# Another order of loads and of every engine's list in attention and the first block

## What was changed

The lists of all five engines are put in another order for the attention and the first block. In the list of loads, queries and keys of pairs 3, 4 and 5 stand ahead of weight parts and values. TensorE has the scores of pairs 3 and 4 earlier, and one filler matmul of 128x512 (`idle`) less. The sum of `recip` becomes a function of its own (`total`), `first_product` takes the halves one by one, and `pair_forms` the forms one by one. No instruction but the filler is added or removed.

```diff
--- before.py
+++ after.py
@@ -623,21 +623,21 @@
             landed_qk(1)
             load_v(0)
             landed_qk(2)
+            load_qk(3)
             load_a(0, (2, 3))
-            load_qk(3)
             landed_v(0)
+            load_qk(4)
+            landed_qk(3)
             load_v(1)
             landed_a(4)
+            load_qk(5)
+            landed_qk(4)
             load_v(2)
-            landed_qk(3)
-            load_qk(4)
             landed_v(1)
-            load_qk(5)
+            load_v(3)
+            landed_qk(5)
+            load_qk(6)
             landed_v(2)
-            load_v(3)
-            landed_qk(4)
-            load_qk(6)
-            landed_qk(5)
             load_qk(7)
             landed_v(3)
             load_v(4)
@@ -827,22 +827,22 @@
             normalised(2)
             wa_low(0, A11)
             wa_low(0, A12)
+            wa_low(0, S2)
             normalised(3)
-            wa_low(0, S2)
+            normalised(4)
             x_low(0, B11)
-            normalised(4)
             wa_low(0, S3)
-            wa_low(0, A22)
             normalised(5)
             normalised(6)
             x_low(0, B21)
             normalised(7)
+            wa_low(0, A22)
             wa_low(0, S1)
             x_low(0, T3)
             x_low(0, T4)
             x_low(0, T1)
+            wa_low(0, S4)
             x_low(0, B22)
-            wa_low(0, S4)
             wb_low(0, 0)
             wb_low(0, 1)
             wb_low(0, 2)
@@ -967,8 +967,8 @@
                 src = x_blocks(c)[0].get(k, t_form[:, c, k, :, :])
                 nc.scalar.activation(xf_hi[:, c, k, :, :], src, ACT.Copy).then_inc(s_xf_hi, 1)
 
-            def first_product(t):
-                for u in range(2):
+            def first_product(t, units=(0, 1)):
+                for u in units:
                     act.wait_ge(s_m, products(t, M1, u))
                     if t > 0:
                         act.wait_ge(s_u, 6 * (t - 1) + u + 1)
@@ -1110,67 +1110,68 @@
             nc.scalar.activation(warm[:, :], ones[:, 0:1].bitcast(F32), ACT.Exp)
             exps(0)
             exps(1)
+            exps(2)
             pT_copy(0, 0)
             pT_copy(0, 1)
-            wa_high(0, A11)
-            exps(2)
             att_out(0)
             pT_copy(1, 0)
-            pT_copy(1, 1)
+            exps(3)
+            wa_high(0, A11)
             wa_high(0, A12)
             wa_high(0, S2)
             wa_high(0, S3)
-            exps(3)
+            pT_copy(1, 1)
+            exps(4)
+            wa_high(0, A22)
+            pT_copy(2, 0)
             att_out(1)
+            pT_copy(2, 1)
+            wa_high(0, S1)
             x_high(0, B11)
-            pT_copy(2, 0)
-            pT_copy(2, 1)
-            exps(4)
             att_out(2)
             pT_copy(3, 0)
             pT_copy(3, 1)
             exps(5)
             att_out(3)
-            wa_high(0, A22)
+            exps(6)
             pT_copy(4, 0)
+            x_high(0, B21)
+            first_product(0, [0])
             pT_copy(4, 1)
-            exps(6)
-            wa_high(0, S1)
-            x_high(0, B21)
+            pT_copy(5, 0)
+            exps(7)
             att_out(4)
-            pT_copy(5, 0)
             pT_copy(5, 1)
-            exps(7)
+            first_product(0, [1])
             x_high(0, T2)
-            first_product(0)
+            pT_copy(6, 0)
             att_out(5)
-            pT_copy(6, 0)
             x_high(0, T3)
             pT_copy(6, 1)
             x_high(0, T4)
+            att_out(6)
+            pT_copy(7, 0)
             wa_high(0, S4)
-            att_out(6)
             x_high(0, T1)
-            pT_copy(7, 0)
             pT_copy(7, 1)
             x_high(0, B22)
             rectified(0, C11)
+            att_out(7)
             wb_high(0, 0)
             h_high(0, C11)
-            att_out(7)
             wb_high(0, 1)
-            wb_high(0, 2)
+            x_high(1, B11)
             rectified(0, C21)
             squared(0, C21)
             h_high(0, C21)
+            wb_high(0, 2)
+            wb_high(0, 3)
             rectified(0, C22)
             squared(0, C22)
             h_high(0, C22)
-            wb_high(0, 3)
             rectified(0, C12)
             squared(0, C12)
             h_high(0, C12)
-            x_high(1, B11)
             x_high(1, B21)
             x_high(1, T2)
             x_high(1, T3)
@@ -1337,11 +1338,14 @@
                                         smax[:, n % 2, 0:2 * groups(n)].unsqueeze(2).to_broadcast(p_ap.shape),
                                         ALU.subtract).then_inc(s_less, 1)
 
-            def recip(n):
+            def total(n):
                 g = 2 * groups(n)
                 dve.wait_ge(s_exp, n + 1)
                 nc.vector.tensor_reduce(ssum[:, n % 2, 0:g], raw_prob[:, n % PROBS, 0:g, keys_of(n).start:KW + 1],
                                         AX.X, ALU.add).then_inc(s_sum, 1)
+
+            def recip(n):
+                g = 2 * groups(n)
                 dve.wait_ge(s_sum, n + 1)
                 if n > 1:
                     dve.wait_ge(s_prob, n - 1)
@@ -1431,7 +1435,7 @@
                 nc.vector.tensor_tensor(t_form[:, c, T1, pair, :], ps[:, OBANK + 1, 0:HT],
                                         x_blocks(c)[0][B11][:, pair, :], ALU.subtract).then_inc(s_t[c], 1)
 
-            def pair_forms(n):
+            def pair_forms(n, *which):
 
 
                 c, pair = divmod(n, PAIRS)
@@ -1441,7 +1445,7 @@
                     return tile.rearrange("p (m r) -> p m r", r=STRIDE)
 
                 dve.wait_ge(s_att, n + 1)
-                for k in (T2, T3, T4):
+                for k in which:
                     if k == T2:
                         dve.wait_ge(s_t[c], t_done(c, T1))
                         other = by_residue(t_form[:, c, T1, kt, :])
@@ -1680,67 +1684,79 @@
             scores_less(0)
             scores_max(1)
             scores_less(1)
+            total(0)
             recip(0)
+            total(1)
+            scores_max(2)
             recip(1)
-            scores_max(2)
             scores_less(2)
+            total(2)
+            recip(2)
+            scores_max(3)
+            scores_less(3)
             first_sum(S1)
             first_sum(S3)
-            recip(2)
             first_sum(S2)
-            pair_t1(0)
-            scores_max(3)
-            scores_less(3)
-            first_sum(S4)
-            recip(3)
-            pair_t1(1)
             scores_max(4)
             scores_less(4)
+            pair_t1(0)
+            total(3)
+            recip(3)
+            total(4)
+            pair_t1(1)
             scores_max(5)
             recip(4)
+            first_sum(S4)
             scores_less(5)
             scores_max(6)
+            total(5)
             scores_less(6)
             recip(5)
             scores_max(7)
+            total(6)
             recip(6)
             t_forms(0, T2)
             scores_less(7)
+            total(7)
+            recip(7)
             pair_t1(4)
             t_forms(0, T4)
-            recip(7)
             t_forms(0, T3)
             pair_t1(5)
             x_low(0, T2)
-            pair_forms(6)
+            pair_forms(6, T2)
+            pair_forms(6, T3)
             second_sum(0, 0)
+            pair_forms(6, T4)
             c_block(0, C11, 0)
             c_block(0, C11, 1)
             square(0, C11, 0)
+            square(0, C11, 1)
             second_sum(0, 1)
-            square(0, C11, 1)
+            third_sum(0, 0)
+            pair_forms(7, T2)
             h_low(0, C11, 0)
-            third_sum(0, 0)
+            h_low(0, C11, 1)
             third_sum(0, 1)
-            h_low(0, C11, 1)
             c_block(0, C21, 0)
             c_block(0, C21, 1)
-            pair_forms(7)
+            pair_forms(7, T3)
             fourth_sum(0, 0)
+            c_block(0, C22, 0)
+            pair_forms(7, T4)
             h_low(0, C21, 0)
             h_low(0, C21, 1)
-            c_block(0, C22, 0)
             fourth_sum(0, 1)
             c_block(0, C22, 1)
             c_block(0, C12, 0)
+            c_block(0, C12, 1)
             y_tile(0, 0)
             h_low(0, C22, 0)
-            c_block(0, C12, 1)
             h_low(0, C22, 1)
             y_tile(0, 1)
+            y_tile(0, 2)
             h_low(0, C12, 0)
             h_low(0, C12, 1)
-            y_tile(0, 2)
             y_tile(0, 3)
             y_tile(0, 4)
             y_tile(0, 5)
@@ -2215,40 +2231,40 @@
             scores(0)
             scores(1)
             scores(2, idle=5)
-            prob_transposes(0, 0, idle=5)
+            prob_transposes(0, 0, idle=4)
             prob_transposes(0, 1)
+            scores(3)
+            outputs(0)
             prob_transposes(1, 0)
-            outputs(0)
             prob_transposes(1, 1)
-            scores(3)
-            outputs(1)
+            scores(4)
             prob_transposes(2, 0)
             prob_transposes(2, 1)
```

(14 more changed lines are left out.)

## The computation

```python
scores = np.where(masks[None], scale * np.matmul(q, k.transpose(0, 1, 3, 2)), -1e9)
attn = np.exp(scores - np.max(scores, axis=-1, keepdims=True))
attn = attn / (np.sum(attn, axis=-1, keepdims=True) + 1e-09)
x = np.matmul(attn, v)                       # (2, 8, 576, 64) -> (1152, 512)
h = np.maximum(x @ w_in, 0.0)                # 512 -> 2048
x = h * h @ w_out                            # 2048 -> 512
for e in range(4):                           # experts of 1024
    out += p[:, e:e + 1] * (np.maximum(x @ w1[e], 0.0) @ w2[e])
```

## Baseline

| what | value |
|---|---|
| time, median of 3 runs | 607.88 us (607.62 to 610.39) |
| the profiled execution's own time | 607.38 us |
| its span | 605.6 us |
| TensorE matmuls (PE) | 592.1 us busy, 98% of the span |
| VectorE (DVE) | 479.7 us, 79% |
| ScalarE (ACT) | 353.1 us, 58% |
| GpSimd (POOL) | 225.6 us, 37% |
| chain that ended last | PE 88%, DVE 6%, DMA 3% |

### Profiler output for the unedited kernel

How to read it: one execution, slowest core, us unless ns; L and a number is a source line. 1 busy time by engine, 2 the same in 40 slices (tenths; PEclk the granted TensorE clock), 3 DMA queues, 4 the chain that set the end, 5 groups by cost and what they waited for, 6 DMA issues and landing times.

```text
span 605.6 us, 12792 instructions
## 1 busy us (share of the span) xinstructions
PE 592.1 (98%) x4858; PEld 583.1 (96%) x4858; DVE 479.7 (79%) x814; ACT 353.1 (58%) x675; POOL 225.6 (37%) x181
## 2 busy tenths in 40 slices
PE   8899999999999989999999999999999999999996
PEld 6799999999999989999999999999999999999996
DVE  6787595746837898959987987987987987987795
ACT  2688373514523754466575676676676666667544
POOL 5697944550560746363203303303303303302000
PEclk9999999999999999999999999999999999999999
DMA  7853020220310211001102202202202202100005
GB/s 259 271 189 139 2 71 2 72 69 2 110 70 2 71 69 70 1 29 63 63 28 71 70 2 90 71 19 70 71 1 90 70 21 71 70 1 2 1 0 158
DMA packets 17500, 39.39 MB, mean 65 GB/s; under 512 B 2720, under 2 KB 2976, under 8 KB 17440
## 3 DMA queue, kind: packets, MB, share of 16 engines
q1 hardware_dynamic: 17360, 38.43, 18.8%
q10 hardware_dynamic: 80, 0.15, 0.1%
HBM read 36.19 MB, written 2.38 MB: 64 GB/s over the span
## 4 chain that ended last, share of the span: by engine, by line
PE 88%; DVE 6%; DMA 3%; issue 1%; SPq 1%; ACT 1%; ACTq 0%; DVEq 0%
PE ps L2039 29%; PE ps L2041 28%; PE ps L2040 28%; DMA k_buf<-in_k 3%; DVE fc_lo L1596 1%; PE ps L2027 1%; DVE h_raw L1590 1%; PE ps L1982 1%; PE ps L1995 1%; DVE acc L1635 1%; DVE acc L1623 1%; DVE acc L1655 1%; DVE t_form L1424 0%; DVE k_buf L1671 0%; PE ps L2207 0%
## 5 line engine op out<-in xcount | busy, mean ns | idle before, releaser
L2039 PE MATMUL ps<-xf_hi,wa_hi 128*128 128x288 f32 x672 | 199.8, 297 | 2.7 <-DVE xf_lo L1393 1.7
L2040 PE MATMUL ps<-xf_lo,wa_hi 128*128 128x288 f32 x672 | 198.2, 295 | 0.0
L2041 PE MATMUL ps<-xf_hi,wa_lo 128*128 128x288 f32 x672 | 197.7, 294 | 0.0
L2039 PE MATMUL ps<-fc_hi,wc_hi 128*128 128x288 f32 x448 | 132.9, 297 | 0.7 <-DVE ps L1655 0.5
L2040 PE MATMUL ps<-fc_lo,wc_hi 128*128 128x288 f32 x448 | 132.2, 295 | 0.0
L2041 PE MATMUL ps<-fc_hi,wc_lo 128*128 128x288 f32 x448 | 131.7, 294 | 0.0
L2039 PEld LDWEIGHTS ps<-xf_hi,wa_hi 128*128 128x128 f32 x672 | 125.9, 187 | 3.9 <-issue 3.4
L2041 PEld LDWEIGHTS ps<-xf_hi,wa_lo 128*128 128x128 f32 x672 | 126.5, 188 | 0.0
L2040 PEld LDWEIGHTS ps<-xf_lo,wa_hi 128*128 128x128 f32 x672 | 126.1, 188 | 0.0
L1596 DVE TENSOR_TENSOR fc_lo<-h_raw,fc_hi 128x576 fp32r<-128x576 f32 x112 | 84.7, 775 | 17.8 <-ACT fc_hi L1051 17.7
L2039 PEld LDWEIGHTS ps<-fc_hi,wc_hi 128*128 128x128 f32 x448 | 83.9, 187 | 1.4 <-issue 1.4
(11 more groups left out here) (126 smaller groups left out, 1013.9 us busy)
## 6 DMA issues: line engine op xcount, KB each, us to landing
raw_a<-in_wa SPq DMA_DIRECT2D x48, 256.0 KB, 3.6
raw_c<-in_wc SPq DMA_DIRECT2D x16, 512.0 KB, 4.1
raw_b<-in_wb SPq DMA_DIRECT2D x8, 512.0 KB, 5.1
q_buf<-in_q SPq DMA_DIRECT2D x8, 288.0 KB, 3.9
share<-shares_row SPq DMA_DIRECT2D x8, 288.0 KB, 3.1
result<-rows_out SPq DMA_DIRECT2D x12, 192.0 KB, 2.3
k_buf<-in_k SPq DMA_DIRECT2D x15, 144.0 KB, 3.7
v_loc<-in_v_near SPq DMA_DIRECT2D x4, 512.0 KB, 3.8
```

The costliest lines, as they stand in the source:

```text
L2039: nc.tensor.matmul(dst, a_hi, b_hi, start=first, stop=False, skip_group_check=True)
L2040: nc.tensor.matmul(dst, a_hi, b_lo, start=False, stop=False, skip_group_check=True)
L2041: return nc.tensor.matmul(dst, a_lo, b_hi, start=False, stop=last, skip_group_check=True)
```

## Timing with the edit

Change in run time: +0.59%.

The changed kernel took 611.14 us (median of 10 runs, 610.57 to 615.97), the kernel before 608.26 us (10 runs): a ratio of 1.0059, with a 95% interval of 1.0043 to 1.0074. It is slower by about 3 us. The profiled execution took 610.57 us, with a span of 608.8 us.

What follows compares the result with a forecast made beforehand. TensorE was taken as the bound, its matmuls 98% of the span after about 33 us, so only attention holes counted: 3.2 + 0.1 - 2.2, about 1 us of gain. Forecast 606.9 us, between 604.8 and 609.2 us.

Steps and rivals of the forecast that it cites:

- the stretch after 33 us: TensorE after about 33 us: no wait in the rows read, so only its holes in the attention can be won.
- the reciprocal's earlier place: Behind the attention holes: GpSimd's A22 moves behind the probabilities, while the reciprocal comes earlier; no size given.
- The gain of 1 us in attention: TensorE's attention: holes of 3.2 us and 0.1 us for the filler won, 2.2 us of new holes lost.
- The 2.26 us wait for pair 4's keys: TensorE before the scores of pair 4: this wait goes, as pair 4 should land near 19 us.
- 0.81 us opened before scores 3: Behind the first transposes, TensorE arrives near 14 us and pair 3 lands near 14.5: hole of 0.5 to 1 us.
- The forecast waits before scores 5 and 6: These scores come earlier in TensorE's order, the bytes due before pair 6 unchanged: 0.5 and 0.9 us.
- The rival in the prediction: Later weights hold ScalarE's and VectorE's lists; 2 to 3 us holes before outputs, about 609.5 us; slower by over 0.5%: 0.09.

## Looking back

### Why the prediction was wrong

- **The main cause.** The new lists from the scores of pair 6 on lose about 3 us: with these alone put back, in four engines, the kernel took 607.99 us instead of 611.14, as the kernel before (608.27 in that session; ratio 1.0005, 0.9987 to 1.0022). The largest single part that was isolated is VectorE's sum and reciprocal of pair 7, put ahead of the T1 form of pair 4 and the T4 form (the forms are the block sums that the first products read). Back in its place it gave 609.71 us, 1.4 us less. Moved alone in the kernel before, it opened a wait of 2.09 us on TensorE, and the stretch from the scores of pair 7 to the second layer took 22.78 us in the profile instead of 19.78.
- **How it costs.** In the changed kernel the sum waits 0.82 us for exponentials that ScalarE ends at 36.90 us, and the forms stand behind it. That wait is the small part: T1 of pair 4 could not begin before about 37.6 us anyhow, as it needs a copy of outputs 4, which TensorE now takes later; with the reciprocal back it began at 37.61 us, here at 37.96. The large part is a meeting. The earlier reciprocal lets GpSimd's multiplication for pair 7 begin at 38.12 us, just ahead of T4 (38.27). T4 behind this multiplication and T3 behind the subtraction after it took 1.75 and 1.84 us; with the reciprocal back in its place they took 0.75 and 0.69. So T3 ends at 41.78 us, against 40.35 with the reciprocal back and 39.22 before the change. ScalarE's copy of transposes stands behind T3's high part, and TensorE waits 0.82 us for it.
- **A further part** is TensorE's late order: kept as changed, with the other late lists put back, it took 610.18 us, with waits of 0.66 and 0.73 us before the outputs of pairs 6 and 7. In the last of these the transposes are the instruction right before the outputs, and the copy between the two (0.49 us) has nothing to hide behind; before, half of a product stood between them. The parts do not add up: TensorE's old late order with the others' new one took 611.88 us. With the reciprocal put back and copies and transposes moved away from the outputs behind them in two more places, two waits went, two others opened (0.64 and 0.41 us) and the median stayed at 610.35 us, in part because half of its executions ran at a lower granted clock (608.85 to 609.85 us without that). How the remaining 1.7 us (609.71 - 607.99) split up among single moves stays open.
- **The step that failed: the stretch after 33 us was counted as zero.** The prediction saw that TensorE had no waits there and took from this that only the holes in attention count. It looked at when GpSimd ends the low parts of the late forms, and it named the reciprocal's earlier place as a help for GpSimd, without asking what stood behind it in VectorE's list or what the earlier GpSimd would meet. A stretch without a hole cannot be won, but it can be lost, and this one was: from the scores of pair 7 to the second layer it measured 22.80 us against 19.78, and 0.30 us of that are transposes that only moved.
- **The gain of 1 us in attention,** forecast from the waits that the earlier loads of keys would close, was also not found. The 2.26 us wait for pair 4's keys did go (0.34 us is left), and 0.81 us opened before scores 3, where 0.5 to 1 was forecast. That this size came out is partly luck: TensorE was there at 14.99 us, not near 14, and the scores began at 15.80, while pair 3's keys were to land near 14.5. Not forecast were 0.91 us for a copy of transposes that ScalarE took behind four weight conversions, and 0.41 us for a T1 form that VectorE took behind the scores of pair 4. The forecast waits before scores 5 and 6 (0.5 and 0.9) are not in the profile of the changed kernel. With loads and early lists as changed and the late lists put back, the ratio of 1.0005 leaves room for a gain of at most 0.8 us (0.0013 of 608 us).
- **The other side was named for another reason.** The rival in the prediction was that late weights hold ScalarE's and VectorE's lists, which was to cost 2 to 3 us and end at about 609.5 us. Lists in which one item holds up others did cost that, but not by weights: all loads stayed as changed in the run of 607.99 us.

### What to carry to other kernels

In a list that an engine takes in order, look at what stands behind each moved item, not only at the item: one that has to wait, put ahead of ready ones, delays all of them. Look also at what it releases on another engine: the reciprocal that came earlier let a GpSimd multiplication begin 0.15 us ahead of a VectorE form, and two forms then took 3.59 us instead of 1.44. Keep something between a transpose and the matmul that needs its copy, and move lists of several engines together: TensorE's late list put back alone gave 611.9 us, those of the other three engines alone 610.2, and all four 608.0. A stretch in which the limiting engine never waits belongs in a prediction as a risk.

### What the runs showed of the hardware

Two things were not expected. The first is the meeting of VectorE and GpSimd told above: a form that took 0.69 to 0.75 us otherwise took 1.75 and 1.84 us when it was issued during a GpSimd multiplication or subtraction, and ended 0.61 to 0.62 us after it. Where the form began first, it was GpSimd's multiplication that took longer, 1.68 and 1.70 us instead of 1.29. The profile counts that time as busy time of the instruction, so a longer instruction can be a wait.

The second is TensorE's clock. With TensorE's late list alone put back, the table by stretch shows the granted clock (the column after TensorE's busy time) behind the 1.76 us wait:

```profile
37.00:39.00 2.00, 0.89 (x7) 1.00 0.77 288
39.00:41.00 2.00, 1.35 (x64) 0.79 0.62 207
41.00:43.00 2.00, 2.00 (x22) 0.50 0.03 9
43.00:45.00 2.00, 2.00 (x18) 0.85 0.00 0
```

It fell to half, the lower of its two levels (1.2 of 2.4 GHz), and six transposes took 1.54 us there instead of 0.88 in the same profile. With the loads alone changed it fell likewise behind the wait of 2.65 us, while in the kernel before it stayed at 1.00 behind the wait of 2.26 us. With the reciprocal and two more neighbours put back, half of the executions had a mean granted clock of at least 0.999 and took 608.85 to 609.85 us, the others 0.990 to 0.997 and 610.85 to 613.63. So a hole can cost more than its length, and not in every execution.
